# Two routed feed-forwards after agent attention: group factors fetched into a second buffer, second-stage weight work by halves

## The edit

In both feed-forwards the gate factors and token numbers of group s+1 are taken out of `xin` at the end of group s into a buffer of their own, `meta_next`, after `meta_next` of group s has been copied to `meta`. The counter `f.meta`, on which the load of group s+2 waits, so reaches its value one group earlier. The second stage's weight work has one set of helpers and semaphores for w1 and w2, numbered i = 0 to 15, two groups each; VectorE takes the maximum and the low part in halves of 512 columns, and the loop over the first 32 groups has two groups in its body in place of four.

```diff
@@ -156,9 +156,11 @@
         cum = sb("cum", [P, E], bf16)
         posi = sb("posi", [P, 4, 4], i32)
         meta = sb("meta", [P, 4, 2])
+        meta_next = sb("meta_next", [P, 4, 2])
         tok = sb("tok", [P, 8])
         wmax = sb("wmax", [P, 2, 2 * E])
         wsc = sb("wsc", [P, 10])
+        wsc2 = sb("wsc2", [P, 2])
         cexp = sb("cexp", [P, 2, E])
         c8 = sb("c8", [P, 4, E])
         ci = sb("ci", [P, 64], i32)
@@ -309,6 +311,21 @@
             t = w_stage(m, w, e)
             eng.dma_start(t if w == 0 else t.rearrange("p (c d) -> p c d", d=D), src).then_inc(FF[m].wld[w], 16)
 
+        def next_stage(i, half=None):
+
+            h = F if half is None else F // 2
+            return wst[:, bass.ds((i % 2) * F + (half or 0) * h, h)]
+
+        def next_part(i, part, half=None):
+
+            h = F if half is None else F // 2
+            return W[:, bass.ds(i * (2 * F) + (W_M + part * F + (half or 0) * h), h)]
+
+        def next_load(eng, w, e):
+            src = w_src(1, w)(bass.ds(e, 1) if not isinstance(e, int) else slice(e, e + 1))
+            t = wst[:, w * F:(w + 1) * F]
+            eng.dma_start(t if w == 0 else t.rearrange("p (c d) -> p c d", d=D), src).then_inc(FF[1].wld[0], 16)
+
         def w_part(m, w, part, eoff):
 
             return W[:, bass.ds(eoff + (m * W_M + w * 2 * F + part * F), F)]
@@ -480,8 +497,14 @@
                     w_load(pool, 0, w, e + 1)
                 w_reduce(0, w, E - 1)
             pool.wait_ge(FF[0].wlo[1], E)
-            for w in range(2):
-                w_load(pool, 1, w, 0)
+            next_load(pool, 0, 0)
+            pool.wait_ge(FF[1].wld[0], 16)
+            next_load(pool, 1, 0)
+
+            def next_reduce(i):
+                wait_apart(pool, (FF[1].wam[0], i + 1))
+                pool.partition_all_reduce(wsc[:, 2:3], wsc[:, 0:1], P,
+                                          bass.bass_isa.ReduceOp.max).then_inc(FF[1].war[0], 1)
 
             def scatter(r, slot, done, target, bound, width, nt, per, tail=False):
 
@@ -513,12 +536,14 @@
                 def body(s, part=None, e=None):
 
                     if part in (0, 2):
-                        w_reduce(1, part // 2, e)
+                        next_reduce(e * 2 + part // 2)
                     scatter(r, 0, s + 2, target, bound, width, 4, 16)
                     if part in (1, 3):
-                        wait_apart(pool, (FF[1].wlo[part // 2], e + 1))
+                        i = e * 2 + part // 2
+                        wait_apart(pool, (FF[1].wlo[0], i * 2 + 2))
                         with pool.If(e < E - 1):
-                            w_load(pool, 1, part // 2, nc.s_assert_within(
+                            wait_apart(pool, (FF[1].wld[0], i * 16 + 32))
+                            next_load(pool, part // 2, nc.s_assert_within(
                                 e + 1, 0, E - 1, skip_runtime_bounds_check_because="the branch is for e + 1 < E"))
                     landed(s + 1)
 
@@ -549,6 +574,11 @@
                 act.wait_ge(f.wsc[w], e + 1)
                 act.activation(w_part(m, w, 0, e * W_E), w_stage(m, w, e), ACT.Copy,
                                scale=wsc[:, 4 + w:5 + w]).then_inc(f.whi[w], 1)
+
+            def next_high(i):
+                f = FF[1]
+                act.wait_ge(f.wsc[0], i + 1)
+                act.activation(next_part(i, 0), next_stage(i), ACT.Copy, scale=wsc[:, 4:5]).then_inc(f.whi[0], 1)
 
             def k_step(u, trip):
                 if u.ok:
@@ -675,8 +705,8 @@
                             y_copy(s)
                         if c == 3:
                             post_square(s)
-                            if part in (1, 3):
-                                w_high(1, part // 2, e)
+                            if part == 1:
+                                next_high(e)
                         if c == 4:
                             x_high(s + 1, 1 - j)
                         if c == 5:
@@ -686,9 +716,9 @@
 
                 x_high(0, 0)
                 if m == 0:
-                    with act.Fori(0, 4 * E, 4) as s:
-                        for j in range(4):
-                            body(s + j, j % 2, j, s // 4)
+                    with act.Fori(0, 4 * E, 2) as s:
+                        for j in range(2):
+                            body(s + j, j, j, s // 2)
                 with act.Fori(4 * E if m == 0 else 0, SURE, 2) as s:
                     for j in range(2):
                         body(s + j, j)
@@ -734,6 +764,32 @@
                 dve.wait_ge(f.wld[w], e * 16 + 16)
                 RED(wsc[:, w:w + 1], w_stage(m, w, e), AX.X, ALU.max,
                     apply_absolute_value=True).then_inc(f.wam[w], 1)
+
+            def next_absmax(i, half):
+                f = FF[1]
+                if half == 0:
+                    dve.wait_ge(f.wld[0], i * 16 + 16)
+                ch(RED(wsc2[:, half:half + 1], next_stage(i, half), AX.X, ALU.max, apply_absolute_value=True))
+                if half == 1:
+                    ch.wait()
+                    TT(wsc[:, 0:1], wsc2[:, 0:1], wsc2[:, 1:2], ALU.max).then_inc(f.wam[0], 1)
+
+            def next_scale(i):
+                f = FF[1]
+                dve.wait_ge(f.war[0], i + 1)
+                ch(TS(wsc[:, 6:7], wsc[:, 2:3], 1e-30, None, ALU.max))
+                ch.wait()
+                ch(dve.tensor_copy(wmax[:, 1, bass.ds(i, 1)], wsc[:, 6:7]))
+                ch(dve.reciprocal(wsc[:, 8:9], wsc[:, 6:7]))
+                ch.wait()
+                TS(wsc[:, 4:5], wsc[:, 8:9], WS, None, ALU.mult).then_inc(f.wsc[0], 1)
+
+            def next_low(i, half):
+                f = FF[1]
+                if half == 0:
+                    dve.wait_ge(f.whi[0], i + 1)
+                STT(next_part(i, 1, half), next_stage(i, half), wsc[:, 4:5], next_part(i, 0, half),
+                    ALU.mult, ALU.subtract).then_inc(f.wlo[0], 1)
 
             def w_scale(m, w, e):
                 f = FF[m]
@@ -1052,21 +1108,29 @@
                 ch.wait()
                 TS(tab[:, m, 0, 0:L], tb[:, 6, 0:L], float(DUMP), None, ALU.add).then_inc(f.tab, 1)
                 fch = Chain(dve, f.ch)
-                KB = (24, 1)[m]
+                KB = (25, 2)[m]
 
                 def x_low(s, slot):
                     dve.wait_ge(f.xhi, s + 1)
                     TT(xl[slot], ps[:, 5, :], xh[slot], ALU.subtract).then_inc(f.xlo, 1)
 
-                def meta_copy(s, j):
-
-                    e = dve.value_load(tab[0:1, m, 4, bass.ds(s, 1)], min_val=0, max_val=E - 1)
+                def meta_fetch(s, j):
+
+                    e = dve.value_load(tab[0:1, m, 4, bass.ds(s, 1) if not isinstance(s, int) else slice(s, s + 1)],
+                                       min_val=0, max_val=E - 1)
+                    fch(TS(meta_next[:, :, 0], xin[j][:, :, D], cexp[:, m, bass.ds(e, 1)], None, ALU.mult))
+                    dve.tensor_copy(meta_next[:, :, 1], xin[j][:, :, D + 1]).then_inc(f.meta, 1)
+
+                def meta_shift(s):
+
+                    dve.wait_ge(f.meta, s + 2)
                     if m == 1:
                         dve.wait_ge(r.k, s + 1)
                         dve.wait_ge(r.pos, s + 2)
-                    fch(TS(meta[:, :, 0], xin[j][:, :, D], cexp[:, m, bass.ds(e, 1)], None, ALU.mult))
-                    dve.tensor_copy(meta[:, :, 1], xin[j][:, :, D + 1]).then_inc(f.meta, 1)
-
+                    else:
+                        fch.wait()
+                    fch(dve.tensor_copy(meta[:, :, :], meta_next[:, :, :]))
+                    fch.wait()
 
                 def post_3(s):
                     if m == 1:
@@ -1122,23 +1186,19 @@
                     place_out(1, 4, 0, fch, tv(14, 4))
 
                 def body(s, j, part=None, e=None):
-                    fch.at, fch.n = s * KB + 1, 0
+                    fch.at, fch.n = s * KB + 2, 0
                     for c in range(FCH):
                         dve.wait_ge(f.hhi, s * FCH + (c + 1))
                         STT(hl[c], ps[:, c % 4, :], 0.0, hh[c], ALU.max, ALU.subtract).then_inc(f.hlo, 1)
-                        if c == 0 and part in (0, 2):
-                            w_absmax(1, part // 2, e)
-                        if c == 0 and part in (1, 3):
-                            w_scale(1, part // 2, e)
-                        if c == 6 and part in (1, 3):
-                            w_low(1, part // 2, e)
+                        if c in (0, 2) and part == 0:
+                            next_absmax(e, c // 2)
+                        if c == 0 and part == 1:
+                            next_scale(e)
+                        if c in (5, 6) and part == 1:
+                            next_low(e, c - 5)
                         if c == 0:
                             fch.wait()
-                            if m == 1:
-                                dve.wait_ge(f.meta, s + 1)
                         if c == 3:
-                            if m == 0:
```

(31 more changed lines are left out.)

## The program it belongs to

```python
# attention: q, k, v are (2, 11456, 128), agents (2, 49, 128)
agent_v = softmax(scale * agents @ k.T) @ v
x = softmax(scale * q @ agents.T) @ agent_v        # 22912 tokens of 128 numbers
# then twice, with different routers and weights (E = 8 experts, F = 1024):
expert_idx = argmax(logits, axis=1)                # one expert per token
gate_w = probs[arange(N), expert_idx]
for e in range(E):
    mask = expert_idx == e
    h = maximum(x[mask] @ w1[e], 0.0)
    out[mask] = gate_w[mask, None] * (h @ w2[e])
```

## Baseline

| | |
|---|---|
| median of 3 runs | 1658.73 us (1657.83 to 1666.64) |
| profiled execution, its own time | 1663.49 us |
| its span in the trace | 1661.4 us |
| mean granted TensorE clock | 0.92 |
| busy: TensorE / VectorE / ScalarE / GpSimd | 88% / 66% / 57% / 35% |
| TensorE busy, 700 to 800 us (m = 0) | 92.69 of 100 us, clock 1.00 |
| TensorE busy, 1300 to 1400 us (m = 1) | 97.59 of 100 us, clock 1.00 |
| VectorE busy in the same two stretches | 78.29 and 55.84 us |

### Profiler output for the unedited kernel

The page is one execution under the profiler, slowest core; times in us unless marked ns, Lnnn a source line. Parts: engine busy times, 40 slices in busy tenths (PEclk is TensorE's granted clock), DMA queues, the critical chain, the costliest instruction groups (busy, mean ns, idle before and its releaser), DMA issues.

```text
span 1661.4 us, 36575 instructions
## 1 busy us (share of the span) xinstructions
PE 1469.1 (88%) x8056; PEld 873.2 (53%) x8057; DVE 1092.7 (66%) x4578; ACT 949.6 (57%) x2624; POOL 584.5 (35%) x653
## 2 busy tenths in 40 slices
PE   5877799988499999999999999779999999999995
PEld 4875688878244445444444555434444444444442
DVE  2665499999667777777777676645555555555553
ACT  2643377777356666666666666535555555556553
POOL 2011167777623333333332233213232333333332
PEclk7878776676699999999999999989999999999998
DMA  4657533332311212121211111121111111111111
GB/s 124 184 164 221 167 98 100 108 99 74 109 33 52 64 51 68 56 66 49 64 51 39 38 48 42 40 74 50 40 51 38 51 38 48 40 49 42 47 50 30
DMA packets 76378, 118.54 MB, mean 71 GB/s; under 512 B 13999, under 2 KB 37785, under 8 KB 76329
## 3 DMA queue, kind: packets, MB, share of 16 engines
q1 hardware_dynamic: 52649, 63.22, 14.5%
q0 software_dynamic: 22528, 52.65, 10.1%
q10 hardware_dynamic: 1152, 2.13, 0.4%
HBM read 77.59 MB, written 41.54 MB: 72 GB/s over the span
## 4 chain that ended last, share of the span: by engine, by line
PE 26%; DVE 25%; DMA 18%; issue 16%; ACT 7%; DVEq 3%; SPq 3%; POOL 1%; ACTq 1%; POOLq 0%
DMA arena<-sorted 15%; PE ps L1326 4%; ACT arena L673 3%; PE ps L1348 3%; PE ps L1346 3%; PE ps L1347 3%; PE ps L1356 3%; PE ps L1358 3%; PE ps L1357 3%; DVE arena L1128 3%; SPq L398 3%; PE ps L1218 3%; DVEq L1063 2%; ACT arena L663 2%; DMA wst<-in_moe_w 2%
## 5 line engine op out<-in xcount | busy, mean ns | idle before, releaser
L1128 DVE SCALAR_TENSOR_TENSOR arena<-ps,arena 128x512 f16<-128x512 f32 x736 | 496.9, 688 | 336.4 <-ACT arena L673 332.5
L673 ACT ACTIVATE arena<-ps 128x512 f16<-128x512 f32 x736 | 442.1, 601 | 409.8 <-PE ps L1348 400.7
L491 POOL DMA_INDIRECT sorted<-arena,posi x368 | 359.3, 976 | 491.4 <-DVE posi L912 361.1
L491 POOL DMA_INDIRECT out<-arena,posi x188 | 182.6, 971 | 384.4 <-ACT arena L663 324.9
L1356 PE MATMUL ps<-arena,W 128*128 128x512 f16 x736 | 278.9, 379 | 13.7 <-DVE arena L1128 11.3
L1346 PE MATMUL ps<-arena,W 128*128 128x512 f16 x736 | 280.7, 381 | 7.3 <-issue 4.3
L1348 PE MATMUL ps<-arena,W 128*128 128x512 f16 x736 | 280.7, 381 | 0.0
L1347 PE MATMUL ps<-arena,W 128*128 128x512 f16 x736 | 280.6, 381 | 0.0
L1358 PE MATMUL ps<-arena,W 128*128 128x512 f16 x736 | 278.9, 379 | 0.0
L1357 PE MATMUL ps<-arena,W 128*128 128x512 f16 x736 | 278.9, 379 | 0.0
L1218 PE MATMUL ps<-agT,kT 128*128 128x98 f32 x720 | 125.2, 332 | 17.6 <-ACT kT L558 17.3
(11 more groups left out here) (196 smaller groups left out, 2076.1 us busy)
## 6 DMA issues: line engine op xcount, KB each, us to landing
arena<-sorted SPq DMA_DIRECT2D x96, 260.0 KB, 2.7
wst<-in_moe_w POOLq DMA_DIRECT2D x32, 512.0 KB, 4.7
kring<-in_k SPq DMA_DIRECT2D x44, 256.0 KB, 3.0
vring<-in_v SPq DMA_DIRECT2D x44, 256.0 KB, 3.5
kring<-in_q SPq DMA_DIRECT2D x44, 256.0 KB
sorted<-arena,posi POOLq DMA_INDIRECT x368
out<-arena,posi POOLq DMA_INDIRECT x188, 2.3
sorted<-padrow SPq DMA_DIRECT2D x9, 260.0 KB, 3.6
```

Of the source, the lines that this page charges most:

```text
L491: pool.indirect_dma_start(target, bass.IndirectOffsetOnAxis(ap=posi[0:n, slot, c:c + 1], axis=0), rows[slot][0:n, c, 0:width], None, bound ...
L673: act.activation(hh[c], ps[:, c % 4, :], ACT.Relu).then_inc(f.hhi, 1)
L1128: STT(hl[c], ps[:, c % 4, :], 0.0, hh[c], ALU.max, ALU.subtract).then_inc(f.hlo, 1)
```

## On the chip

The edit saved 3.3% of the run time.

| | before | after |
|---|---|---|
| median | 1659.81 us (4 runs, 1657.83 to 1666.64) | 1605.93 us (4 runs, 1604.20 to 1607.69) |
| profiled execution / its span | 1663.49 / 1661.4 us | 1605.83 / 1604.2 us |
| mean granted TensorE clock | 0.92 | 0.93 |

The ratio is 0.9668, with a 95% interval of 0.9638 to 0.9698: 54 us less.

A forecast was written before the change was run, and what follows sets the result against it. The prediction took TensorE to set the pace in both feed-forward stages, its one steady gap being the wait for the load. Its sum was 1659 - 52 + 6 = 1613 us; it predicted 1614 us, range 1604 to 1636.

The forecast's parts named there:

- The main cause: Both feed-forwards: x transposes wait for the next group's load; copying factors one group earlier removes this, 52 us in all.
- The size by stage: Load waits removed in 46 groups per feed-forward: 0.72 us a group in the first, 0.42 us in the second; 33 + 19 us.
- The addition of 0.15 us: Added to each TensorE wait: a matmul's modelled end lies 0.38 us after its start, the next start 0.22 us after it.
- 3 to 8 us given back to VectorE's added work: Loss from one more dependent copy per group, some 0.3 us, and more instructions in halved weight work; 6 us in the sum.
- The other side named: First feed-forward: copy and split weight work delay low halves over 1.2 us a group, 55 us, ending about 1662; no separate chance.

## Looking back

### Why the prediction was right, and which term missed

**The main cause: the load of a group's rows starts a whole group earlier, and TensorE no longer waits for it.** The prediction said that TensorE sets the pace in both feed-forwards, that its one steady gap is the wait for that load, and that taking the gate factors and token numbers out one group earlier removes it. The change took the program from 1659.81 to 1605.93 us. The waits, 14.8 us in 345 us of the first feed-forward and 10.1 us in 470 us of the second, are gone from the trace: a load was issued 2.8 us before its rows were transposed, and is now issued 13 to 14 us before. With the load alone held back to its old place, everything else changed, the kernel took 1727.6 us; with the second buffer alone 1603.33 us; with the weight work alone 1662.23 us, no faster than before. The Trainium skill, "DMA: Bandwidth & Descriptors", Rules for kernel authors, tells authors to issue a DMA early and wait for it late, so that its fixed cost overlaps with compute; the runs agree, as a load of 2.7 us to landing cost 0.4 to 0.7 us a group until it was issued a group ahead.

**The size by stage.** The prediction gave 0.72 us for each of 46 groups in the first feed-forward, 33 us, and 0.42 us in the second, 19 us: the wait's row plus 0.15 us for the modelled end of the matmul. Measured with the full change: 31.6 and 21.2 us. With the second buffer alone: 33.5 and 22.1 us. The addition of 0.15 us was needed: the rows' idle time alone would have given 0.57 and 0.27 us a group, 39 us in all, where the stages lost 52.8.

Where the time went is told by the time from the start of one TensorE instruction to the start of the next, summed over the first feed-forward from its first to its last upward matmul (one profiled execution each):

| us | before | second buffer alone | weight work alone | the change | the change, copy made five times |
|---|---|---|---|---|---|
| all | 610.0 | 576.6 | 613.3 | 577.4 | 590.4 |
| downward matmul to x transposes: the wait for the load | 42.1 | 9.9 | 43.2 | 9.9 | 9.9 |
| first to fourth x transpose | 17.5 | 15.0 | 17.5 | 15.0 | 15.0 |
| downward to upward matmul | 62.2 | 62.3 | 65.7 | 65.7 | 65.8 |
| upward to downward matmul | 70.8 | 70.9 | 69.4 | 69.4 | 69.3 |
| router's matmuls to downward matmul (first low half) | 5.1 | 5.1 | 5.1 | 5.1 | 12.2 |
| x transposes to downward matmul (second low half) | 5.0 | 6.0 | 5.0 | 5.0 | 9.2 |

The wait for the load was worth 32.2 us, 0.70 us a group, close to the forecast. Besides, the four transposes of a group follow each other 2.5 us faster in all when their rows have long been there; why was not shown. In the second feed-forward the same two are 19.3 us, as forecast, and 2.4 us.

**The term that missed: 3 to 8 us given back to VectorE's added work.** The prediction took 6 us off the gain of the first feed-forward, for one more dependent copy in each group and for the weight work in halves. The table shows some 2 us. The halves cost 2.1 us, with and without the second buffer: 3.5 us more from downward to upward matmuls, 1.4 us less from upward to downward ones. The copy cost 1.0 us without the halves and nothing with them. The 3.5 us fit the new order on VectorE: a half of the weights' low part (L791) now stands ahead of the low part of the next group's x (L1115), for which the upward matmul (L1412) waits, here 0.45 us after the start ahead of it and not 0.22:

```profile
706.11 0.74 DVE L791 SCALAR_TENSOR_TENSOR W<-wst,wsc,W  x1
...
706.77 0.68 DVE L1115 TENSOR_TENSOR arena<-ps,arena 128x512 f16<-128x512 f32 x1
...
707.14 0.38 PE L1424 MATMUL ps<-arena,W 128*128 128x512 f16 x1
...
707.59 0.39 PE L1412 MATMUL ps<-arena,W 128*128 128x512 f16 x1
```

No run puts that half behind the x part, so this order as the cause is argued and not shown. The times alone cannot tell 2 us: the ratios to the kernel before with and without the weight work, 0.9668 and 0.9658, have overlapping intervals.

The copy is cheap because it fits into idle time, and not because copies are: four further ones, 0.82 us a group, cost 12.2 us in the first feed-forward and 0.4 us in the second. They appear where TensorE takes the first and the second low half of the next group, 7.1 and 4.2 us, and almost only in groups in which VectorE was late already: 0.6 us in each of the 16 groups with the weights' scale and low part, 0.1 to 0.2 us in the 16 with their maximum, nothing in plain groups. So a price per copy cannot be had by dividing the 12.2 us by four.

**The sum of the misses.** The first feed-forward gained 4.6 us more than the 27 that were left after the price: 4 us of it are the price, 1.6 us lie in the wait and the transposes, and 0.9 us go the other way behind the last upward matmul. The second gained 2.2 us more than the 19, the transposes above all. One more us is the step from a sum of 1613 to a forecast of 1614, for which no reason was given. The measured 1605.93 us lie 1.9 us inside the lower end of the range, so the price put in by caution nearly carried the time out of it.

**The other side named, VectorE as the limit of the first feed-forward at about 1662 us, did not come.** It needed 1.2 us more of delay in each of 46 groups; after the change TensorE waited 3.5 us in 335 us for VectorE, before 4.8 us in 345. But it is the next limit there: a group in which VectorE makes the weights' scale and low part takes 13.1 us from transposes to transposes, a plain one 12.2 us, so 16 such groups hold, by estimate, some 14 us.

### What to carry to other kernels

When a small piece of a buffer is read late and the rest early, copy the small piece out early: the buffer is free sooner, and the load that refills it goes off the path. Take the size of such a gain from the waits on the engine that sets the pace (plus the difference between a matmul's modelled duration and its spacing), not from the load's share of the chain. Price an added operation in each kind of group by itself, and against the idle time that its engine has there: one copy of 0.17 us cost 0 to 1.0 us in 46 groups, four more (0.82 us) cost nothing in plain groups and 0.6 us in each of those where VectorE was late already. When an operation is split, look at what its first half now stands ahead of.

### What the runs showed of the hardware

- A register read on VectorE that stands behind a wait for VectorE's own last result costs more than the read itself shows elsewhere. With the second buffer and the load held back, the operation that uses the register stood idle 0.88 us with the read behind the copy. In the kernel before, without such a wait, it was 0.63 us in the first feed-forward, and 0.25 us in the second, where an operation of 0.68 us runs just ahead. With the read moved ahead of the copy it was 0.16 us in the second feed-forward, which took 543.4 us and not 563.1; in the first the copy then stood idle 0.61 us in its place.
- With the load held back, gaps of TensorE in the first feed-forward grew from 0.57 to 1.25 us on average, once in 13 to 15 us, and its granted clock was 0.97 and not 1.00. In the second, with 0.80 us on average, it stayed at 1.00. After one wait of 1.59 us, matmuls started 0.43 us apart (1.2 GHz) and not 0.22 (2.4 GHz); TensorE had been busy up to that wait but for 0.50 us, 4 us ahead of it. Another wait of 1.50 us with the same 0.50 us ahead left the clock at full, so the length of the wait does not decide it alone. The two spacings agree with the Trainium skill, "TensorE: Matmul & The Clock Gate", Wait — 56ns, not 53.3ns?, which has 426.7 and 215.7 ns for 512 columns. The slow matmuls cost some 17 of the 48 us by which that stage was longer than before.
- Four x transposes whose rows had just landed took 0.38 us from the first start to the fourth, and 0.33 us where the rows had been there for 10 us. The reason is open.
- A load that starts 0.3 to 0.4 us later in the group took 3.0 us to land in the first feed-forward and not 2.7. The reason is open.
